# First chunk of a chunked linear-attention and two-MLP kernel: tree shared by VectorE and GpSimd, attend in the final layout, second chunk's level 0 ahead of the first gate

### What does this kernel compute?

```python
# B, H, S, D = 2, 8, 768, 48; d_model 384, d_ff 1536, 1536 tokens
for t in range(S):
    cur = einsum('bhd,bhe->bhde', u * k[t], v[t])
    y[t] = einsum('bhd,bhde->bhe', r[t], state + cur)
    state = w[t][..., None] * state + einsum('bhd,bhe->bhde', k[t], v[t])
x = y as (B*S, H*D)
xn = x / sqrt(mean(x*x) + 1e-6) * rms_g
x = (silu(xn @ w_gate) * (xn @ w_val)) @ w_out
out = ((x @ w_a) * (x @ w_b)) @ w_out2
```

### What was edited?

- Tree of the first chunk: VectorE makes the first product; GpSimd makes each further one just ahead of its k update, instead of all seven first.
- The first chunk has a copy of v of its own, with the heads padded to 64 columns. Attend writes all 128 rows in the layout that the MLP takes (two matmuls accumulate, one for the head, one for a 16-column piece of the last heads). The squares are taken, and the norm reads, straight from PSUM; the eviction and the repack of that chunk are gone.
- Attend comes ahead of the transposition of k; the state update moves from slot 33 to 21 and is a copy, since the state is zero.
- Every engine runs slots 0 and 1 of the second chunk (its level 0) ahead of the first MLP step.
- The weight splits are spread otherwise: ten low ones on VectorE, eight on GpSimd. Twelve raw loads stand ahead of the second chunk's w, r and k in the queue, in place of six.
- The table of Silu is loaded by a one-column activation behind the first root.
- The warm-up matmuls go from 12 and 14 to 18 and 8.

```diff
-FIRST = dict(diag=(9, 13), r_flat=(None, None), k_token=15, kt_copy=(20, 21), attend=16, evict=(17, 18),
-             sums=(18, 19), s_update=33, mean=19, inverse=20, newton=22, norm=24, split=25)
+FIRST = dict(diag=(9, 13), r_flat=(None, None), k_token=17, kt_copy=(19, 19), attend=16, evict=(17, 18),
+             sums=(None, None), s_update=21, mean=18, inverse=20, newton=22, norm=24, split=25)
 BONUS_AHEAD = 33
 
-WARM_FIRST, WARM_LEVEL, WARM_TAIL, WARM_BETWEEN = 12, 0, 0, 14
+WARM_FIRST, WARM_LEVEL, WARM_TAIL, WARM_BETWEEN = 18, 0, 0, 8
+AHEAD = 2
 CONSTS = C + T + NM * T // 2
 STEP_W = 2 * DM
 NSTEPS = 3 * NJ // 2
-RAW_SLOTS = 6
 EPS = 1e-6
 
 
@@ -103,10 +104,13 @@
 
 ORDER2 = sorted(range(NSTEPS), key=free_step)
 
-EARLY_HI = (2, 3, 4, 5, 6, 7)
-EARLY_LO = (12, 13, 14, 15)
-
-SPLIT_STEPS = (0, 1, 2, 3, 4, 4, 4, 5, 5, 6, 6, 8, 9, 9)
+EARLY_HI = {0: (0, 1, 2), 2: (3, 4), 4: (5,), 28: (6, 7), 29: (8,), 30: (9,)}
+FIRST_HI = {0: (10,), 1: (11,), 2: (12,), 3: (13,), 4: (14,), 5: (15,), 6: (16,), 7: (17,)}
+
+EARLY_LO = {11: (0, 1), 13: (2,), 14: (3,)}
+POOL_LO = (4, 5, 12, 13, 14, 15, 16, 17)
+POOL_EARLY = 2
+FIRST_LO = {0: (6,), 1: (7,), 2: (8,), 3: (9,), 4: (10,), 5: (11,)}
...
+        def double_products(engine, L):
+
+            two = block_products(L).rearrange("p (b two) -> p b two", two=2)
+            return engine.tensor_tensor(block_products(2 * L), two[:, :, 0], two[:, :, 1], ALU.mult)
...
-                sp.wait_ge(y_copied, chunk_n(q, B - 1))
+                sp.wait_ge(y_copied, chunk_n(q - 1, B - 1))
...
             load_wr(0)
-            load_v(0)
-            sp.dma_start(gcol[:], g_col).then_inc(g_in, 16)
             sp.wait_ge(k_in, 16)
             sp.wait_ge(w_in, 16)
-            for s in range(RAW_SLOTS):
+            for s in range(RAW_SLOTS - 2):
+                raw_load(s)
+            for part in range(2):
+                sp.dma_start(v_wide[part], v_first[:, part]).then_inc(v_first_in, 16)
+            sp.dma_start(gcol[:], g_col).then_inc(g_in, 16)
+            load_v(0)
+            for s in range(RAW_SLOTS - 2, 2 * RAW_SLOTS):
                 raw_load(s)
             for q in range(NQ):
                 if q + 1 < NQ:
-                    if q != 1:
-                        load_wr(q + 1)
+                    load_wr(q + 1)
                     load_k(q + 1)
-                repack(q)
+                if q:
+                    repack(q)
                 if q + 1 < NQ:
                     load_v(q + 1)
                 if q == 0:
-                    for s in range(RAW_SLOTS, RAW_SLOTS + 10):
-                        raw_load(s)
-                    load_wr(2)
-                    for s in range(RAW_SLOTS + 10, NSTEPS):
+                    for s in range(2 * RAW_SLOTS, NSTEPS):
...
+            def tree_step(q, n):
+
+                L = LEVELS[n]
+                if n:
+                    pool.wait_ge(tree_done, q * NL + n)
+                if q and L == LEVELS[-1]:
+                    pool.wait_ge(s_upd, chunk_n(q - 1, B - 1))
+                double_products(nc.gpsimd, L).then_inc(tree_done, 1)
...
-            for q in range(NQ):
+            pool.wait_ge(w_in, 16)
+            for li in range(NL):
+                if li:
+                    tree_step(0, li)
+                for c in range(B):
+                    update_k(0, li, c)
+            pool.wait_ge(k_upd, update_n(0, NL - 1, B - 1))
+            pool.wait_ge(y_done, B)
+            nc.gpsimd.memset(place["flat"][ROWB // 2:ROWB], 0.0).then_inc(pool_set, 1)
+            pool.wait_ge(pool_set, 4)
+            for n in POOL_LO[:POOL_EARLY]:
+                low_part(nc.gpsimd, pool, n).then_inc(wlo_pool, 1)
+            for q in range(1, NQ):
+                if q <= 2:
+                    pool.wait_ge(wlo_pool, (POOL_EARLY, len(POOL_LO))[q - 1])
                 build_tree(q)
                 for li in range(NL):
                     for c in range(B):
                         if q < NQ - 1 or li < NL - 1:
                             update_k(q, li, c)
+                if q == 1:
+                    pool.wait_ge(k_upd, update_n(q, NL - 1, B - 1))
+                    for n in POOL_LO[POOL_EARLY:]:
+                        low_part(nc.gpsimd, pool, n).then_inc(wlo_pool, 1)
...
+                    if q == 0:
+                        nc.scalar.activation(hid[:, 0, 0:1], ones[:, 0:1], ACT.Silu)
...
-            nc.vector.memset(y_ps[:], 0.0).then_inc(zeroed, 1)
-            nc.vector.memset(o_ps[0][:], 0.0).then_inc(zeroed, 1)
-            nc.vector.memset(place["st"], 0.0).then_inc(zeroed, 1)
+            dve.wait_ge(w_in, 16)
+            double_products(nc.vector, LEVELS[0]).then_inc(tree_done, 1)
...
+                if q == 0:
+                    dve.wait_ge(pool_set, 3)
+                    for rows in HALF:
+                        last = nc.vector.tensor_copy(both[rows, :, rows], up[rows])
...
-            def first_evict(c):
-
-                dve.wait_ge(squared, chunk_n(0, c))
-                t = slice(c * C, (c + 1) * C)
-                yy = y_bank(0, c)[0:ROWS, :].rearrange("p (g t) -> p g t", g=PAIRS)
-                nc.vector.tensor_copy(y3[0:ROWS, t], yy[:, KD, :])
-                nc.vector.tensor_copy(xr[0:ROWS, :, t], yy[:, 0:KD, :]).then_inc(y_copied, 1)
...
-                    dve.wait_ge(repacked[i], 32 * (q + 1))
-                    if q == 0 and i == 0:
+                    if q:
+                        dve.wait_ge(repacked[i], 32 * q)
+                        last = nc.vector.scalar_tensor_tensor(xr[:, i], xr[:, i], gcol[:, i:i + 1], inv,
+                                                              ALU.mult, ALU.mult)
+                    else:
                         dve.wait_ge(g_in, 16)
-                    nc.vector.scalar_tensor_tensor(xr[:, i], xr[:, i], gcol[:, i:i + 1], inv,
-                                                   ALU.mult, ALU.mult).then_inc(xn_done, 1)
+                        for c in range(B):
+                            t = slice(c * C, (c + 1) * C)
+                            last = nc.vector.scalar_tensor_tensor(xr[:, i, t], y_rows(0, c)[:, i], gcol[:, i:i + 1],
+                                                                  inv[:, t], ALU.mult, ALU.mult)
+                    last.then_inc(xn_done, 1)
...
+            def first_attend(c):
+
+                if c == 0:
+                    pe.wait_ge(v_first_in, 32)
+                for k in range(KD):
+                    for part in range(2):
+                        for half in range(2):
+                            o = y_bank(0, c)[ROWB * half:ROWB * (half + 1), k * C:(k + 1) * C]
+                            h = 2 * (KD if part else k) + half
+                            last = nc.tensor.matmul(o, v_wide[part][:, c, k, half, :], amat[:, c, h, :],
+                                                    start=part == 0, stop=part == 1)
+                last.then_inc(y_done, 1)
...
+            for k in range(AHEAD):
+                attention(1, k)
+
+            def next_slot(n, k):
+                if n or k >= AHEAD:
+                    attention(n + 1, k)
...
+def wide_heads(a):
+
+    a = a.reshape(C, B, H, D)
+    out = np.zeros((C, 2, B, KD, 2, ROWB), np.float32)
+    for k in range(KD):
+        for half in range(2):
+            out[:, 0, :, k, half, :D] = a[:, :, 2 * k + half]
+            out[:, 1, :, k, half, D:] = a[:, :, 2 * KD + half, 16 * k:16 * (k + 1)]
+    return out
```

More of the change, by code:

```diff
@@ L61 @@
 HSLOTS = 4
+RAW_SLOTS = 6
 SLOTS = 3 * NJ
@@ L142, in constant_columns, with splits_at, build @@
     return np.concatenate(cols, 1).astype(np.float32)
-def splits_at(i, early):
+def splits_at(i, first):
     if i < NJ:
-        return [n for n in range(early, NSTEPS) if SPLIT_STEPS[n - len(EARLY_LO)] == i]
+        return first.get(i, ())
     return [NSTEPS + n for n in range(NSTEPS) if (NQ - 1) * NJ + free_step(ORDER2[n]) == i]
-def build(nc, r_t, k_t, w_t, v_s, u_col, g_col, shape_consts, wts1, wts2, out):
+def build(nc, r_t, k_t, w_t, v_s, v_first, u_col, g_col, shape_consts, wts1, wts2, out):
     ctx = ExitStack()
@@ L202, in build @@
         squares = place["sq"][0:ROWS].rearrange("p (g t) -> p g t", g=PAIRS)
-        first_squares = hid[0:ROWS, 1].rearrange("p (g t) -> p g t", g=PAIRS)
+        first_squares = [part.rearrange("p (k t) -> p k t", k=KD) for part in (place["sq"][:, 0:KD * C], hid[:, 1, 0:KD * C])]
         st = place["st"][0:ROWS].rearrange("p (c g e) -> p c g e", c=B, g=PAIRS)
-        raw1 = x2[:, :, :].rearrange("p k t -> p (k t)")
-        raw2 = arena
+        raw1 = x2[:, :, :].rearrange("p k t -> p (k t)").rearrange("p (z a f) -> p z a f", a=2, f=DM)
+        raw2 = arena.rearrange("p (z a f) -> p z a f", a=2, f=DM)
+        v_wide = [place[name][:, 0:B * DM].rearrange("p (c k h f) -> p c k h f", c=B, k=KD, h=2)
+                  for name in ("flat", "xr")]
         g_ps = psum("g_ps", [P, 512])
@@ L221, in build @@
```

(158 more changed lines are left out.)

### What did one profiled run look like?

One profiled execution on the slowest core, in us unless ns is written; L12 is line 12 of the kernel. 1 busy time (PEld: TensorE's weight loads), 2 busy tenths in 40 slices (PEclk: granted clock), 3 DMA queues, 4 the chain that ended last, 5 costly groups with the idle time before them and its releaser, 6 DMA issues.

```text
span 587.4 us, 13828 instructions
## 1 busy us (share of the span) xinstructions
PE 553.2 (94%) x5922; PEld 486.2 (83%) x5922; DVE 291.5 (50%) x538; ACT 244.8 (42%) x532; POOL 106.5 (18%) x132
## 2 busy tenths in 40 slices
PE   5688878999999999999999999999999999999997
PEld 5477778889888898989889998888888888888885
DVE  5788658773585469366825577322132221322211
ACT  2651875365528433853465556312232122321222
POOL 6835311360046015402500000000000000000000
PEclk9589998999999999999999999999999999999999
DMA  8243271102110301210002900000001000010001
GB/s 225 97 144 108 59 191 42 34 3 64 31 35 15 80 2 35 59 35 3 3 2 72 417 4 0 1 0 1 0 2 54 1 1 0 0 55 1 0 2 54
DMA packets 10669, 28.35 MB, mean 48 GB/s; under 512 B 1840, under 2 KB 4848, under 8 KB 9840
## 3 DMA queue, kind: packets, MB, share of 16 engines
q1 hardware_dynamic: 10208, 26.88, 14.6%
q10 hardware_dynamic: 400, 0.58, 0.4%
HBM read 24.51 MB, written 2.36 MB: 46 GB/s over the span
## 4 chain that ended last, share of the span: by engine, by line
PE 71%; DVE 13%; ACT 6%; issue 5%; POOL 2%; DMA 1%; SPq 1%; DVEq 0%; ACTq 0%
PE g_ps L1015 7%; PE v_ps L1015 7%; PE g_ps L1016 7%; PE g_ps L1017 7%; PE v_ps L1017 7%; PE v_ps L1016 7%; PE o_ps L1021 6%; PE o_ps L1015 4%; PE o_ps L1016 4%; PE o_ps L1017 4%; PE o_ps L1022 3%; DVE arena L707 2%; DVE w_lo L353 2%; PE a_ps L911 2%; DVE arena L774 2%
## 5 line engine op out<-in xcount | busy, mean ns | idle before, releaser
L849 DVE TENSOR_TENSOR hid<-v_ps,hid 128x256 f32<-128x256 f32 (+1 forms) x108 | 55.4, 513 | 196.9 <-PE v_ps L1017 174.5
L660 ACT ACTIVATE h_both<-hid 128x256 fp32r<-128x256 f32 (+1 forms) x108 | 52.7, 488 | 169.4 <-DVE hid L849 169.0
L1015 PE MATMUL g_ps<-x_hi,w_hi 128*128 128x256 f32 (+1 forms) x324 | 105.6, 326 | 3.1 <-ACT hid L644 2.6
L1015 PE MATMUL v_ps<-x_hi,w_hi 128*128 128x256 f32 (+1 forms) x324 | 105.7, 326 | 0.0
L1016 PE MATMUL g_ps<-x_lo,w_hi 128*128 128x256 f32 (+1 forms) x324 | 103.4, 319 | 0.0
L1017 PE MATMUL g_ps<-x_hi,w_lo 128*128 128x256 f32 (+1 forms) x324 | 103.4, 319 | 0.0
L1016 PE MATMUL v_ps<-x_lo,w_hi 128*128 128x256 f32 (+1 forms) x324 | 103.2, 318 | 0.0
L1017 PE MATMUL v_ps<-x_hi,w_lo 128*128 128x256 f32 (+1 forms) x324 | 103.0, 318 | 0.0
L644 ACT ACTIVATE hid<-g_ps 128x256 f32<-128x256 f32 (+1 forms) x108 | 49.0, 454 | 126.1 <-PE g_ps L1017 125.5
L477 POOL TENSOR_TENSOR arena<-arena 112x256 f32<-112x256 f32 x82 | 79.7, 987 | 102.9 <-PE a_ps L911 91.4
L1021 PE MATMUL o_ps<-h_both,w_hi 128*128 128x512 f32 x216 | 82.2, 410 | 3.1 <-DVE w_lo L353 3.1
(11 more groups left out here) (94 smaller groups left out, 688.6 us busy)
## 6 DMA issues: line engine op xcount, KB each, us to landing
x<-wts SPq DMA_DIRECT2D x18, 384.0 KB, 4.8
arena<-wts SPq DMA_DIRECT2D x6, 1152.0 KB, 11.2
arena<-w_t SPq DMA_DIRECT2D x6, 448.0 KB, 4.6
arena<-r_t SPq DMA_DIRECT2D x12, 192.0 KB, 3.5
arena<-v_s SPq DMA_DIRECT2D x6, 384.0 KB, 3.3
arena<-k_t SPq DMA_DIRECT2D x5, 448.0 KB, 4.7
out<-x SPq DMA_DIRECT2D x4, 384.0 KB, 2.9
out<-x SPq DMA_DIRECT2D x3, 256.0 KB, 2.2
```

The costliest lines, as they stand in the source:

```text
L660: nc.scalar.activation(h_part(i, h_hi), hid[:, i % 2, 0:width(n)], ACT.Copy)\
L849: nc.vector.tensor_tensor(both, v_ps[:, 0:width(n)], both, ALU.mult).then_inc(hid_done, 1)
L1015: nc.tensor.matmul(o, w_hi[w][:, f], hi, start=start, stop=False)
```

### What were the times without the change?

| | us |
|---|---|
| median of 3 runs | 590.9 (590.44 to 591.25) |
| the profiled execution's own time | 589.17 |
| its span in the trace | 587.4 |
| PE busy in the span | 553.2 (94%) |
| DVE busy | 291.5 (50%) |
| ACT busy | 244.8 (42%) |
| POOL busy | 106.5 (18%) |

### Did it help?

New time over old: 1.0063, so slower.

| | before | after |
|---|---|---|
| median, us | 591.25 (589.93 to 592.63, 9 runs) | 594.88 (593.69 to 596.73, 9 runs) |
| ratio, 95% interval | | 1.0063 (1.0047 to 1.0078) |
| span of the profiled execution, us | 587.4 | 592.5 |
| PE busy, us | 553.2 | 552.6 |
| POOL busy, us | 106.5 | 120.0 |

The kernel became 0.63% slower; the forecast was 1.7% faster. PE does the same work; it starts it later. From the end of the first item on the two traces run in parallel, 4.7 to 5.1 us apart, so all of the difference arises in the first 110 us. (The medians are 3.6 us apart; the profiled execution of before, 589.17 us, was one of its faster ones.)

A forecast was written before the change was run, and what follows sets the result against it. The prediction took one serial chain to bound the kernel up to the first gate, with PE nearly full later. Its terms, 2.5 + 7 - 3 + 3.5 = 10 us saved, gave 581 us, range 575 to 588.

The forecast's parts named there:

- The new wait: Before the first gate: level 0 also needs the second chunk's r, k and bonus, queued behind twelve weight loads; 3 us lost.
- the strongest way to slower: Second chunk's r, k late, PE stands before first gate beyond 42 us, GpSimd's splits delay weights: 593 us; slower 0.08.
- 12.2 us go, 5 come: After the attend: earlier splits, no eviction or repack remove 12.2 us; squares to norm from PSUM cost about 5; 7 saved.
- The tree: Before the first gate: first product goes to VectorE, small ones slip between GpSimd's k updates; 2.5 of 4.3 us saved.
- The first item: PE's 3.1 us wait for a low split; eight of 18 splits leave VectorE, 1.1 us each; 3 to 4 us saved.

### Why was the prediction wrong?

The forecast was 581 us, 10 us less than before: 2.5 from the tree, 7 behind the attend and 3.5 in the first item, less 3 for a new wait. The kernel took 594.88 us, 3.6 more than before.

The main cause of the slower time is the order of two lists that feed level 0 of the second chunk. In the queue that issues the loads, the change puts twelve raw weight loads ahead of that chunk's w, r and k, and the last of them waits for a low split that GpSimd ends at 39.46 us; r was issued at 40.3 us and landed at 47.4, k was issued at 41.3 and was there at 48.75. In ScalarE's list four weight splits stand ahead of the bonus, the product k times u that level 0 needs. The bonus ran until 50.45 us, and PE, which now makes level 0 ahead of the first gate, waited 10.7 us: level 0 began at 50.55 us in place of 44.41. k came last there, 2.6 us behind the four splits. With w, r and k issued ahead of the last two raw loads the splits came last, level 0 began at 47.73 and the kernel took 592.69 us. With the bonus ahead of the four splits as well, level 0 began at 45.41 and the kernel took 590.18 us, against 591.11 for the kernel before, measured beside them. With level 0 put back behind the first gate, and the loads left as they were, it took 596.06: moving level 0 back does not mend it.

Point by point:

- **The new wait, forecast as 3 us: right mechanism, wrong size.** The forecast saw that r and k stood behind twelve weight loads, six of which wait for low splits, and named this as the strongest way to slower, at 593 us. It gave the wait 3 us without adding up its links: the end of the second GpSimd split (39.46 us), which itself stands behind the attend, the transfers in a busy queue (r landed 6.6 us after its issue, k was there 7.5 us after its own), and 1.7 us of bonus, with the four splits of 0.76 us as the next link behind k. Level 0 came 6.1 us late, and ran at half clock besides, 2.84 us in place of 1.84.
- **"12.2 us go, 5 come", forecast as 7 us saved: the step that failed worst, nothing was saved.** The forecast took three stretches of the chain of waits after the attend, 5.4 us of low splits, 1.35 of eviction and 5.5 of repack, as time that would vanish. Other work ran under all three. In the trace of before (timeline) PE's attend runs until 33.58 us, under the splits that end at 33.85:

```profile
28.47 5.38 DVE L353 TENSOR_TENSOR w_lo<-x,w_hi 128x768 fp32r<-128x768 f32 x4 [2.57 <-PE a_ps L919]
...
30.12 1.95 PE L966 MATMUL y_ps<-arena 128*48 128x128 f32 x16
...
31.86 1.72 PE L966 MATMUL o_ps<-arena 128*48 128x128 f32 x16
...
41.09 0.99 DVE L813 TENSOR_TENSOR x_lo<-arena,x_hi 128x256 fp32r<-128x256 f32 x2
```

  The sums, the root and the Newton steps ran under the eviction and the repack. What VectorE truly waited for the repack was this, in its waits from 28 to 43 us:

```profile
DVE arena L806 <- DMA arena<-arena: 1.5, 2, 0.9
```

  So by these rows less than 2 us could go. In the changed kernel (timeline) the attend is longer, 48 matmul records in place of 32, the state copy of 1.12 us stands ahead of the Newton steps on VectorE, and the norm is six operations of 0.34 us in place of three of 0.48:

```profile
30.27 2.80 PE L1029 MATMUL y_ps<-arena 128*64 128x128 f32 x24
...
33.19 1.53 PE L1029 MATMUL o_ps<-arena 128*64 128x128 f32 x24
...
37.89 1.12 DVE L795 COPY arena<-a_ps 48x384 f32<-48x384 f32 x2 [0.44 <-PE a_ps L991]
...
42.64 0.99 DVE L855 TENSOR_TENSOR x_lo<-arena,x_hi 128x256 fp32r<-128x256 f32 x2
```

  With the eviction and the repack gone, VectorE waits for the sums instead (its waits in the changed kernel, same window):

```profile
DVE arena L828 <- PE o_ps L1037: 4.1, 1, 4.1
```

  From the end of attend to the last split of x it was 8.5 us before (33.58 to 42.08) and 8.9 after (34.72 to 43.63).
- **The tree, forecast as 2.5 us saved: right in size, then lost to two waits that the forecast did not have.** The k updates did start 4.3 us earlier, and PE began the second batch of level 3 at 16.89 us, 2.3 us ahead of before (19.20). There it stood for 4.0 us within a batch, against 0.9 in the kernel before, while loads filled the transfer engines (its own code came late, as far as the traces show), and went on at 21.46; level 5 began 1.0 us behind before (24.39 for 23.39). Then two k updates took 3.38 us beside VectorE's low splits, and level 6 ended 2.2 us behind before (30.51 for 28.26). With those loads held back the stall was 0.5 to 0.7 us; with the splits moved behind level 6 as well the two updates took 1.64 us, and level 6 ended at 25.86, 2.4 us ahead of before.
- **The first item, forecast as 3.5 us saved: right in direction, short in size.** The 3.1 us wait for a low split went, and GpSimd's six late splits, 1.9 us each and not 3, held up nothing that PE waits for. But PE now waits 3.1 us for ScalarE, in two waits, the longer (2.0 us) behind a weight split and the load of Silu's table. The lag behind the kernel before, read at the gates, was 6.75 us at step 1, 7.69 at step 3, 3.53 at step 9 and 5.05 at step 11; behind the wait of 2.0 us the granted clock was 0.66 (100 to 105 us), as it was in the kernel before from 90 to 95 us behind a wait of 3.1.

With both orders changed and the loads of the stall held back the kernel took 587.18 us, 0.8% (0.5 to 1.1) faster than the kernel before beside it (591.46). So with its lists in order the change holds a gain, near 4 us by the medians and not 10; the two profiled executions are only 0.7 us apart (spans 586.7 and 587.4). Of what is missing, the 7 us behind the attend were for the most part never free. PE still waits 8.4 us ahead of level 0 in that kernel, so it is not shown that no more can be had.

### What carries over to other kernels?

A stretch in the chain of waits is not a saving: before it is counted as removed, look in the timeline at what ran under it and when that ended, since this is the next thing to be waited for. When work is moved ahead in one engine's list, follow each of its inputs back through the lists of the other engines and the load queue, and add the links up in us; a load queue is one list, and one load in it that waits for a slow engine holds all that follow.

### What did the runs show of the hardware?

- PE can stop within a batch of matmuls that nothing in the program holds back: 4.0 us with the transfer engines 76% busy, 2.7 to 3.8 us in the three runs that left those loads where they were, 0.5 and 0.7 us with the loads held back, 0.9 us before. In all eight kernels it stops after the same 346 matmul records and goes on 1.3 to 1.5 us after the end of the second 16 KB packet of the instruction queue; that packet begins at 18.1 to 19.0 us with the loads in place and at 15.4 to 15.6 us with them held back. So late code is the cause as far as these traces can show it; no run moved the packet alone. The Trainium skill, page "Runtime: NRT & Kernel Launch", section "Instruction fetch mechanics", says that an engine fetches its next block of code by a transfer queue of its own while it executes, which is "mostly hidden"; the trace agrees that code comes by transfers, but behind a full load queue it was not hidden.
- A k update of GpSimd that elsewhere takes 0.6 to 1.2 us took 2.80 us in the stretch in which VectorE made low splits, and two took 3.38 us for 1.64 when the splits were moved. The Trainium skill, page "SBUF — State Buffer", section "Who interferes with whom", says that a VectorE instruction with two inputs in SBUF contends with a GpSimd instruction that reads SBUF; these numbers agree.
- A wait of PE costs more than its length: after 10.7 us without work the granted clock was 0.50 and level 0 took 1.0 us longer.
